# Order of the last g values and the next weight split in one slot of four token tiles

### What does this kernel compute?

```python
# attention: q, k, v of shape (4, 8, 576, 64), window of 128, slopes per head
attn = softmax(where(mask, q @ k.T / 8 + bias, -1e9))
x = (attn @ v) laid out as (2304, 512)
# first layer ("moe"): d_model 512, d_ff 2048
r = np.maximum(x @ w_in, 0.0)
x2 = (s * (r * r) + b) @ w_out
# second layer ("moe2"): top two of 8 experts, d_ff 1024
noisy = x2 @ w_gate + log1p(exp(x2 @ w_noise)) * noise
top2, w = two largest of noisy, softmax over the two
out[token] = sum over the two of w * (np.maximum(x2 @ w1[e], 0) @ w2[e])
```

### What was edited?

In slot 16 (`c == C1`, the last but one) of token tiles two to five, ACT's `round_g` of chunk 15 and DVE's `rest_of_g` of chunk 15 are placed ahead of `round_weights` and `rest_of_weights` of the next tile's chunk 1. The instructions, their operands and their waits are the same; only their order on ACT and DVE is another. Tile six has no split in this slot, and tile one had this order already.

```diff
@@ ScalarE, in the loop over t and c @@
-                        if t >= 1 and round_at(t, c) is not None:
+                        if t >= 1 and c != C1 and round_at(t, c) is not None:
                             r, _, p, use = round_at(t, c)
                             round_weights(r, p, use)
                         if c < C1:
                             relus(t, c)
                         if 1 <= c <= C1:
                             round_g(t, c - 1)
                         if beat_at(t, c) is not None:
                             beat(beat_at(t, c))
-                        if t == 0 and round_at(t, c) is not None:
+                        if (t == 0 or c == C1) and round_at(t, c) is not None:
                             r, _, p, use = round_at(t, c)
                             round_weights(r, p, use)
```

### What does the profiler show before the change?

The page is one execution under the profiler, slowest core; times in us unless marked ns, Lnnn a source line. Parts: engine busy times, 40 slices in busy tenths (PEclk is TensorE's granted clock), DMA queues, the critical chain, the costliest instruction groups (busy, mean ns, idle before and its releaser), DMA issues.

```text
span 1088.3 us, 18159 instructions
## 1 busy us (share of the span) xinstructions
PE 1044.8 (96%) x5846; PEld 917.1 (84%) x5847; DVE 656.6 (60%) x1955; ACT 479.1 (44%) x988; POOL 117.9 (11%) x122
## 2 busy tenths in 40 slices
PE   5689999999999999999999999999999999999995
PEld 4588889889889888988989888888888889888884
DVE  6777866766776686664567845654545435445322
ACT  6756665555556456443445333333323323233211
POOL 0000000110020020010020111211121111211211
PEclk9799999999999999999999999999999999999998
DMA  6556754454463343122364525352523515423312
GB/s 185 151 176 202 229 160 153 160 175 145 155 214 102 93 146 98 49 72 104 97 223 155 178 79 175 96 185 72 172 90 112 180 61 185 137 83 101 129 30 97
DMA packets 76473, 147.04 MB, mean 135 GB/s; under 512 B 12012, under 2 KB 12652, under 8 KB 76272
## 3 DMA queue, kind: packets, MB, share of 16 engines
q1 hardware_dynamic: 67440, 125.91, 36.8%
q0 software_dynamic: 8960, 20.21, 5.3%
HBM read 125.09 MB, written 46.78 MB: 158 GB/s over the span
## 4 chain that ended last, share of the span: by engine, by line
PE 89%; DVE 4%; ACT 3%; issue 2%; DMA 1%; SPq 0%; DVEq 0%; POOL 0%; ACTq 0%; POOLq 0%
PE bank L1300 23%; PE bank L1302 23%; PE bank L1301 23%; PE bank L1441 8%; PE bank L1281 3%; PE bank L1268 2%; PE bank L1326 1%; PE bank L1247 1%; PE bank L1449 1%; PE bank L1248 1%; PE bank L1387 1%; PE bank L1394 1%; DVE x_sc L837 1%; ACT x_sc L610 1%; ACT w_now_hi L664 1%
## 5 line engine op out<-in xcount | busy, mean ns | idle before, releaser
L1300 PE MATMUL bank<-w_hi,g_hi 128*128 128x512 f32 x312 | 127.5, 409 | 1.2 <-DVE g_lo L1182 1.2
L1302 PE MATMUL bank<-w_hi,g_lo 128*128 128x512 f32 x312 | 122.4, 392 | 0.0
L670 ACT ACTIVATE relu<-bank 128x384 f32<-128x384 f32 x96 | 47.1, 491 | 170.7 <-PE bank L1302 170.5
L1301 PE MATMUL bank<-w_lo,g_hi 128*128 128x512 f32 x312 | 121.9, 391 | 0.0
L892 DVE SCALAR_TENSOR_TENSOR relu<-relu,sb_scale 128x384 f32<-128x384 f32 x96 | 59.3, 618 | 70.5 <-ACT relu L670 70.5
L532 POOL DMA_INDIRECT rows_scratch<-x,slot x36 | 39.2, 1090 | 522.6 <-DVE x L973 513.4
L759 ACT ACTIVATE g_hi<-bank 128x384 fp32r<-128x384 f32 x56 | 27.5, 492 | 141.4 <-PE bank L1302 141.4
L610 ACT ACTIVATE x_sc<-x_sc,least 128x256 f32<-128x256 f32 (+1 forms) x144 | 69.9, 488 | 12.2 <-DVE least L837 11.9
L1149 DVE SCALAR_TENSOR_TENSOR g_lo<-bank,g_hi 128x384 fp32r<-128x384 f32 x56 | 31.1, 556 | 72.6 <-ACT g_hi L759 72.4
L886 DVE TENSOR_TENSOR w_now_lo<-stage_a,w_now_hi 128x1024 fp32r<-128x1024 f32 x48 | 58.7, 1223 | 23.0 <-ACT w_now_hi L664 22.8
L837 DVE CUSTOM_DVE_ANT_0 x_sc<-bank,nbias 128x256 f32<-128x256 f32 (+1 forms) x144 | 52.9, 405 | 30.9 <-PE bank L1248 22.5
(11 more groups left out here) (210 smaller groups left out, 2751.1 us busy)
## 6 DMA issues: line engine op xcount, KB each, us to landing
stage_a<-in_w_first SPq DMA_DIRECT2D x92, 256.0 KB, 2.9
stage_a<-in_w_second SPq DMA_DIRECT2D x92, 256.0 KB, 3.1
qk_raw<-in_qk SPq DMA_DIRECT2D x144, 128.0 KB, 2.7
y_scratch<-in_blank SPq DMA_DIRECT2D x13, 768.0 KB, 5.9
stage_b<-in_w_first SPq DMA_DIRECT2D x28, 256.0 KB, 2.9
stage_b<-in_w_second SPq DMA_DIRECT2D x28, 256.0 KB, 3.8
rows_scratch<-in_blank SPq DMA_DIRECT2D x8, 774.0 KB, 6.5
rows<-rows_scratch SPq DMA_DIRECT2D x8, 774.0 KB, 7.1
```

What stands on the lines that cost most here:

```text
L670: act.activation(relu[:, (t * C1 + c) % GR, :], h_bank[c % 2][:, 0:TOK1], ACT.Relu).then_inc(relu_ready, 1)
L1300: pe.matmul(psum, lh, rh, start=(first and n == 0), stop=False)
L1301: pe.matmul(psum, lh, rl, start=False, stop=False)
L1302: done = pe.matmul(psum, ll, rh, start=False, stop=(last and n == len(pairs) - 1))
```

### How fast was the old version?

| What | Value |
|---|---|
| Median of 3 runs | 1098.17 us (1096.73 to 1098.33) |
| The profiled execution's own time | 1090.13 us |
| Its span | 1088.3 us |
| TensorE products (PE) busy | 1044.8 us, 96% |
| TensorE weight loads (PEld) busy | 917.1 us, 84% |
| VectorE (DVE) busy | 656.6 us, 60% |
| ScalarE (ACT) busy | 479.1 us, 44% |
| Share of PE in the chain that ended last | 89% |
| Granted TensorE clock, mean | 0.987 of full speed |

### What was expected?

The prediction took TensorE to set the end where the change acts, waiting for DVE's g_lo; 4 x 1.23 = 4.9 us off 1098.17 us gave 1093.4 us, range 1091.8 to 1095.4.

### What happened to the run time?

The edit hardly moved the run time (-0.24%).

| | Median | Runs |
|---|---|---|
| Before | 1096.19 us (1093.31 to 1099.41) | 20 |
| After | 1094.87 us (1090.58 to 1098.59) | 20 |

The ratio is 0.9976, with a 95% interval of 0.9965 to 0.9987: 2.6 us faster by the ratio (1.3 us by the medians). The profiled execution of the changed kernel took 1091.39 us, that of the kernel before 1090.13 us: the one profile says "slower", the 40 runs say "faster".

A forecast was written before the change was run, and what follows sets the result against it.

The forecast's parts named there:

- The direction and the place: Ends of token tiles two to five: TensorE waits for g_lo, 3.8 us in all; faster by over 0.2%, chance 0.92.
- The term of the sum: Ends of tiles two to five: gap 1.12 us plus slower first product make 1.23 us a slot, 4.9 us in all.
- nothing gives it back: Behind the four tile ends: transfers have slack, expert stage begins when TensorE arrives, so little of 4.9 us is lost.
- the range: Time of the whole changed kernel: 1091.8 to 1095.4 us, around 1093.4 us.
- The rival: Token tile ends: the four gaps held TensorE's clock up; without them it stays near 0.983, about 1094 us; no chance given.
- The strongest way to the other side: Next tile's slot 1: weight chunk and loads come later, TensorE waits, 1100 us; slower had chance 0.01.

### Why the time and the direction came out right, and half the gain did not

**The direction and the place were right.** The prediction held that at the ends of token tiles two to five TensorE waits for the last chunk's `g_lo`, which stands behind the split of the next weight chunk on VectorE, and that the new order takes this wait away. The waits for it were 3.8 us in four before and are none after. Both halves are needed: with ScalarE's order changed alone the waits stayed at 3.7 us and the time at a ratio of 1.0006, with VectorE's alone 1.2 us of waits were left (time at a ratio of 0.9995).

**The term of the sum was right: 1.23 us a tile, 4.9 us in all.** The distance between the two products around the gap fell from 1.35 to 0.23 us. With the falls of TensorE's clock (below) nearly all taken out of both kernels the new order gave 4.5 us by the medians (1094.41 against 1089.95 us; 5.1 us on another chip) and 4.8 us by the same products followed through two traces.

**That nothing gives it back was wrong.** The prediction said "Little can give it back". The measured gain was 2.6 us by the ratio of the first runs (0.9976; its interval ends at 3.8 us, short of 4.9), 1.6 us by that of a second set (0.9985) and 2.7 us by that of a third (0.9975). The main cause is TensorE's granted clock: 0.9822 in the mean of 12 runs of the changed kernel against 0.9863 of 35 runs of the kernel before on the same chip. Within each kernel, runs with a clock higher by 0.001 are shorter by about 0.8 us (slope through the differences from the mean of each set, 196 runs; single sets give 0.4 to 1.2, and one stretch of 3.4 us at half clock, which costs 1.55 to 1.6 us and 0.0016 of the mean, gives 1.0), so 0.0041 is some 3.4 us of the 4.9; 1.5 us should remain, and 1.1 us do by the means (1095.43 and 1094.31). On another chip the clocks were 0.9846 and 0.9822, by which 2.9 us should remain, and the means differed by 2.8 us.

**That the time fell into the range was luck in part.** The prediction took its 4.9 us off 1098.17 us, the median of three runs. Twenty runs of the same kernel beside the changed one gave 1096.19 us; 4.9 us off that is 1091.3 us, 3.6 us below the 1094.87 us measured. The start was 2.0 us too high, the gain was taken too large, and the two errors partly cancel.

**Where the clock falls.** Once in each token tile TensorE multiplies the routing's logits in one piece of 24 recorded products, only 16 columns wide, 2.7 us long. All 25 stretches of half clock between 100 us and the last few microseconds, in 14 profiles, begin between 0.5 us ahead of such a piece's end and 1.1 us behind it, with no idle time of TensorE in the 4 us ahead of it or within it. Each lasts 3.4 us, and those that could be priced cost 1.55 to 1.6 us. Not every piece is followed by one: in six profiles with the changed order on VectorE and the logits in one piece there were one to four of them, in three with the old order there and the logits in one piece one or two. The instructions do not decide it alone: the unchanged kernel before has one in tile two in its second profile (176 us) and none there in its first, and the changed kernel had one, four and three in its three profiles. (The first 100 us are left out: every profile has 10 to 20 us of half clock there, which also makes the mean clock of single runs vary.)

With the logits cut into three pieces the clock rose to 0.9877 in the changed kernel and 0.9878 in the kernel before, and the time of the changed kernel fell from 1094.95 to 1089.95 us. The rival, that the four gaps themselves held the clock up, falls with this, since the kernel with spread logits has no gaps and the higher clock; and 2.7 us of idle time put back in the middle of the tiles left the clock at 0.9840 and the time at 1097.44 us. The likeliest link is that the change moves each tile's logits to another time, and in more of the executions to one at which the clock falls. That these pieces are the place is shown; why the new times are worse than the old ones is only argued, and another shift could be luckier.

The Trainium skill's page "TensorE: Matmul & The Clock Gate" says, under "What's actually happening", that the granted clock follows how busy TensorE has been and knows two levels, 2.4 and 1.2 GHz. The levels agree with the traces (1.00 and 0.50). Its section "Why this matters for your kernels" advises to keep out idle gaps of TensorE to avoid drops in mid kernel. Here the drops came with no idle time at all, behind narrow products that the profile counts as busy, so in this kernel keeping out idle gaps was not enough.

**The profile of before was a lucky one.** The prediction took its rows from an execution of 1090.13 us, under all 20 timed ones. It lacks seven late signals in the expert stage that every other profile has, the second one of the same kernel too (4.2 us of waits there against 1.2). Set against the profile after, it makes the change look 1.3 us slower: 4.8 us gained at four tile ends, equal losses from half clock (one stretch of 1.55 us in each), 5.6 us of late signals that the change did not bring, and 0.5 us of small differences elsewhere. The sum did not use those rows, so it was not harmed.

**The strongest way to the other side** was that the weight chunk comes later and the loads behind it too. It did not happen: the copy still starts as soon as chunk 13's product is done (409.59 us in tile four, after 0.36 us of idle time that this product ended), and there is no wait of TensorE for a weight chunk in the list of its waits.

### What carries over to other kernels?

When the same producer feeds a waiting consumer and a distant one, give the waiting one its data first, and price the gap by the distance between the starts around it less the usual distance, not by the wait row alone (1.23 against 0.95 us). A gain of some 0.4% can be eaten by the clock of TensorE: list the granted clock of every run of both kernels, find what stands ahead of each stretch of half clock, and cut long pieces of narrow products apart by wide ones. Take a second profile of the kernel before, before a difference between two single profiles is explained.

### What did the runs show of the hardware?

TensorE's clock went to half behind 2.7 us of products 16 columns wide, without any idle time, in some executions and tiles and not in others; it stayed there for 3.4 us and cost 1.55 to 1.6 us; the same 24 records in three pieces of 0.96 us, with 2 us or more of wide products between them, were never followed by it in the five tiles that had them, in five profiles.

A semaphore that TensorE's transposes raise reached ScalarE 0.9 to 1.1 us after their modelled end (0.19 us once, at the last expert of one profile), only in the first single block of seven experts and only for its second half; wherever else ScalarE waited for such a turn, the lag was 0.04 us. Turning one weight chunk earlier made it 1.6 to 1.7 us late at some experts and 0.25 to 0.3 us at others. It was absent in one execution of fourteen. Its cause wasn't found, and no edit removed it.
